# Both MLP positions of a slot in succession, in a fused kernel of top-k attention, an MLP and an expert layer

**Trace summary.** One profiled execution on the slowest core, in us unless ns is written; L12 is line 12 of the kernel. 1 busy time (PEld: TensorE's weight loads), 2 busy tenths in 40 slices (PEclk: granted clock), 3 DMA queues, 4 the chain that ended last, 5 costly groups with the idle time before them and its releaser, 6 DMA issues.

```text
span 1178.8 us, 24895 instructions
## 1 busy us (share of the span) xinstructions
PE 1105.8 (94%) x7703; PEld 873.2 (74%) x7703; DVE 924.5 (78%) x3453; ACT 739.0 (63%) x1817; POOL 603.5 (51%) x704
## 2 busy tenths in 40 slices
PE   5567899999999999999999999999999999999997
PEld 2344777777688778768877876888977788888886
DVE  6999999999999888999988899993168655536341
ACT  5667886787678567767856876873453444535331
POOL 5798887766766665776666567662000111111211
PEclk9877999999999999999999999999999999999999
DMA  7302011200002110000211000000071365326301
GB/s 244 88 9 64 8 26 26 51 25 7 7 16 54 26 45 16 7 8 16 62 24 40 16 7 7 23 9 1 18 286 32 135 230 193 135 84 229 138 29 42
DMA packets 84009, 73.06 MB, mean 62 GB/s; under 512 B 60518, under 2 KB 64614, under 8 KB 83888
## 3 DMA queue, kind: packets, MB, share of 16 engines
q1 hardware_dynamic: 77712, 56.11, 15.3%
q0 software_dynamic: 3520, 10.75, 2.7%
q10 hardware_dynamic: 2656, 4.74, 1.1%
HBM read 62.14 MB, written 10.22 MB: 61 GB/s over the span
## 4 chain that ended last, share of the span: by engine, by line
PE 81%; DVE 9%; issue 4%; ACT 3%; SPq 1%; DMA 0%; POOL 0%; ACTq 0%; DVEq 0%; POOLq 0%
PE mlp L713 21%; PE mlp L704 17%; PE pv_ps L681 6%; PE sc L652 6%; PE tp L661 4%; PE tp L849 4%; DVE top L1221 3%; PE tp L850 3%; PE tp L853 3%; PE sc L822 3%; PE sc L831 3%; PE sc L823 3%; DVE larger_of L1230 3%; PE prep_ps L625 2%; PE mlp L806 2%
## 5 line engine op out<-in xcount | busy, mean ns | idle before, releaser
L538 POOL TENSOR_TENSOR probs<-scores,probs 128x576 f32<-128x576 f32 x144 | 204.0, 1416 | 205.7 <-ACT probs L959 205.6
L713 PE MATMUL mlp<-g,wout 128*128 128x320 f32 (+1 forms) x1024 | 275.7, 412 | 0.0
L1221 DVE MAX8 top<-larger_of 128x8 f32<-128x288 f32 x576 | 247.0, 449 | 4.5 <-ACT negmax L966 2.0
L713 PEld LDWEIGHTS mlp<-g,wout 128*128 128x128 f32 x1024 | 185.8, 190 | 61.6 <-issue 19.5
L1230 DVE MATCH_REPLACE8 larger_of<-top,larger_of 128x288 f32<-128x288 f32 x432 | 189.2, 443 | 0.0
L704 PE MATMUL mlp<-x_h,win_h 128*128 128x256 f32 (+1 forms) x512 | 165.0, 322 | 12.0 <-ACT mlp L1032 10.1
L704 PE MATMUL mlp<-x_h,win_l 128*128 128x256 f32 (+1 forms) x512 | 152.6, 298 | 0.0
L704 PE MATMUL mlp<-x_l,win_h 128*128 128x256 f32 (+1 forms) x512 | 152.4, 298 | 0.0
L952 ACT COPY scores<-sc 128x288 f32<-128x288 f32 x288 | 102.9, 403 | 55.3 <-PE sc L652 47.6
L1221 DVE MAX8 top<-smaller_of 128x8 f32<-128x288 f32 x288 | 131.7, 457 | 0.0
L982 ACT COPY probs_t<-tp 128x640 f32<-128x640 f32 x144 | 98.8, 686 | 48.2 <-PE tp L662 46.7
(11 more groups left out here) (226 smaller groups left out, 2135.0 us busy)
## 6 DMA issues: line engine op xcount, KB each, us to landing
w_exp<-in_moe_w SPq DMA_DIRECT2D x16, 2048.0 KB, 13.2
raw_q<-in_q SPq DMA_DIRECT2D x64, 64.0 KB, 2.1
raw_k<-in_k SPq DMA_DIRECT2D x32, 128.0 KB, 2.3
vals<-in_v SPq DMA_DIRECT2D x32, 128.0 KB, 2.4
g<-in_moe_w_in SPq DMA_DIRECT2D x8, 512.0 KB, 5.0
wout<-in_moe_w_out SPq DMA_DIRECT2D x1, 4096.0 KB, 17.1
x_rows<-g ACTq DMA_DIRECT2D x12, 256.0 KB, 2.0
x_rows<-g ACTq DMA_DIRECT2D x8, 192.0 KB, 2.1
```

The lines of the kernel that those rows point to most:

```text
L538: pool.tensor_tensor(pr, scores[:, T % NSC, :], pr, ALU.subtract).then_inc(mask_done, 1)
L713: mm = pe.matmul(mlp_ps[bank_][:, 0:NB[blk]], wout[:, c, i * P:(i + 1) * P], g[:, c * NB[blk]:(c + 1) * NB[blk]], start=(c == 0), stop=(c ...
L1221: ins = dve.max(ranks(T, half, 8 * r, 8 * r + 8), folds(T, half))
```

**Timings so far.**

| | before |
|---|---|
| median of the runs | 1180.93 us |
| profiled execution | 1180.56 us, span 1178.8 us |
| TensorE matmuls busy | 1105.8 us (94%) |
| VectorE busy | 924.5 us (78%) |
| ScalarE busy | 739.0 us (63%) |
| GpSimd busy | 603.5 us (51%) |
| chain of waits that ended last | TensorE 81%, VectorE 9%, issue 4%, ScalarE 3% |

**Task.**

```python
scores = scale * np.matmul(q, k.transpose(0, 1, 3, 2))      # (4, 8, 576, 576), head width 64
kth = np.partition(scores, -32, axis=-1)[..., -32:-31]
scores = np.where(scores >= kth, scores, -1e9)
attn = np.exp(scores - scores.max(-1, keepdims=True))
attn = attn / (attn.sum(-1, keepdims=True) + 1e-9)
x = np.matmul(attn, v).transpose(0, 2, 1, 3).reshape(2304, 512)

h = x @ w_in                                                # 512 -> 2048
g = np.where(h > 0.0, h, np.exp(np.minimum(h, 0.0)) - 1.0)
x = g @ w_out                                               # 2048 -> 512

idx = argmax of the cosine logits over 8 experts; gate = its softmax weight
out[idx == e] = gate * (np.maximum(x[idx == e] @ w1[e], 0.0) @ w2[e])
```

**Patch.** On TensorE and on ScalarE position 1 of the MLP follows position 0 directly, ahead of the turn of the probabilities and of the second score half. On VectorE the combination of position 1 (of the slot before) moves forward within the slot, behind the first `larger`.

```diff
@@ TensorE, slot s
                 for step in mlp_steps(s, 0):
                     mlp(*step)
+                for step in mlp_steps(s, 1):
+                    mlp(*step)
                 back = s - 4
                 if 0 <= back < NT:
                     turn(back)
                 if G is not None:
                     score(G, 1)
-                for step in mlp_steps(s, 1):
-                    mlp(*step)
                 if nxt == 0 and t == 1:
                     prep(u + 1, 2)
                 if 0 <= back < NT and ends_group(back):
@@ VectorE, slot s
                 if s + 1 < NT and starts_group(s + 1):
                     larger(s + 1)
+                for step in mlp_steps(s - 1, 1):
+                    mlp(*step)
                 if old is not None:
                     chain.until(("without", old, 0, 1))
                     eight(old, 0, 2)
...
                 if s + 1 < NT and starts_group(s + 1) and not mixed(s + 1):
                     larger(s + 2)
-                for step in mlp_steps(s - 1, 1):
-                    mlp(*step)
```

**Estimate beforehand.** TensorE was taken to bound the kernel where the change acts. Product waits of 23, 2 and 4 us, row blocks 3, late scores 0 and VectorE -4 sum to +28 us, 1208 us; predicted 1207 us, 8 in 10 between 1190 and 1225.

**Effect.** Change in run time: +5.6%.

The kernel with the change takes 1247.06 us (median of four runs, 1245.6 to 1248.44 us) against 1181.03 us of the kernel before: a ratio of 1.0556, with a 95% interval of 1.0538 to 1.0574. It is 66 us slower; 1207 us were predicted.

What follows compares the result with a forecast made beforehand.

Steps and rivals of the forecast that it cites:

- the lost cover of the product: TensorE, transposes to product with the values: without work between, the product waits for ScalarE's copy; 23 us plus 2 us in the drain.
- the work itself stays the same: TensorE: the change alters only how much it waits, not its work; no time was put on the work.
- TensorE bounds the slots, so only its waits count: Where the change acts, TensorE is busy for 196.20 of 200 us, VectorE for 184.11, so TensorE's waits decide.
- In slots without a score half the product waits about 1 us, 25 us in all: About 27 slots: 24, mostly hidden, at 0.95 us make 23 us; three in the drain make 2 us.
- Where a score half stands between, it covers nearly all: 4 us: TensorE, slots with a score half between transposes and product: nearly all the wait is covered, perhaps 4 us in total.
- The wait of row blocks: Turned row block and next hidden chunk in one bank follow directly in half the cases: 8.3 us grows by some 3.
- VectorE's earlier combination of position 1 removes a wait or two, -4 us: VectorE: position 1's combination, moved earlier, removes a wait or two, about -4 us.
- Later score halves cost nothing, since the turn comes later too: VectorE gets delayed second score halves later, but the later turn gives that back: 0 us.
- The other side: ScalarE gets ahead, copies come almost at once, hidden chunks free banks earlier: about 1176 us; faster by over 0.2% got 0.09.

**Why the prediction was wrong: the direction held, the size did not.**

The prediction was +28 us, 1207 us; the kernel took 1247 us, 66 us more than the 1181 us of before. Its main step, the lost cover of the product, was right. What failed is the step by which the work itself stays the same: TensorE's matmuls, put at no change, were busy for 16.0 us longer, because more of them ran at half clock. Two waits were also sized too small, and a gain on VectorE didn't come.

The main cause of the 66 us is that the change put the turn of the probabilities directly ahead of the product that needs it. TensorE transposes, ScalarE must copy the result out of PSUM, and TensorE has nothing between to do. With the turn alone put back between the two MLP positions the kernel took 1196.23 us: 51 of the 66 us are back, 37 us of them as waits of the product and 11 us as shorter busy time of the matmuls. With the score half put back in its stead it took 1255.66 us.

- *TensorE bounds the slots, so only its waits count.* Right. The same instructions took 49.8 us more of waits and 16.0 us more of busy time, together 65.8 of the 67.4 us by which the profiled span grew. But "the work itself stays the same" missed that its speed need not: see the clock below.
- *In slots without a score half the product waits about 1 us, 25 us in all.* Right. The gaps ahead of such products are 0.94 us in the mean (32.8 us in 35 slots, of which 6.7 us in seven were there before): 26 us. The Trainium skill says (PSUM — Partial Sum Buffer, Engine vs sequencer instructions) that ScalarE's queue is strict FIFO and that matmuls start and complete in program order. The trace agrees: in a slot at 484 us the copy came only behind the Relu and the Exp of position 1, and the product started 0.10 us behind the copy.
- *Where a score half stands between, it covers nearly all: 4 us.* Mis-sized. The gaps ahead of the 45 such products are 0.28 us in the mean, 12.8 us in all (0.2 us before).
- *The wait of row blocks (turned finished rows, and the hidden chunk behind them) grows by 3 us.* Mis-sized: 11.2 us. Where a row block follows the second of two hidden chunks, it waits for VectorE to free the bank of the first. VectorE does so at the end of its slot, and the turn and the score half don't stand between any more: nine waits of 1.4 to 1.9 us. VectorE's moved combination may have a share: alone, on the kernel before, it raised these waits from 2.4 to 7.9 us; with the whole change they are 15.0 us. The schedule of another engine should have been laid beside the new order, not only ScalarE's.
- *The clock had no term.* This is the largest miss: the matmuls were busy for 16 us longer. The trace after has 41 us at half clock (1.2 instead of 2.4 GHz) between 130 and 850 us in nine drops, each during or up to 2.3 us behind a wait of 1.4 to 2.3 us at a row block; before it is 6.8 us. With the old order in the row blocks' slots alone the kernel took 1221.11 us, and 14 us were left at half clock; the waits that this took away, 13 us, are half of the 26 us, and matmuls that were busy for 10.7 us less are most of the other half. With dead transposes of the identity in nine of these waits the six drops behind them were gone, and the kernel, with more work in it, took 1237.19 us, 10 us less. At the 0.35 us for each us at half clock that this run shows, the 34 us that the change added are worth 12 us by estimate; by the matmuls' spacing at either clock (213 and 120 ns) it is 14 us. Another 2.7 us of the 16 fall behind the slots, where the trace after has one more stretch of 6.8 us at half clock. The Trainium skill describes (TensorE: Matmul & The Clock Gate, HAM oscillation — how this bites in real kernels) a kernel whose waits between bursts of matmuls take the clock down again and again. This trace agrees in kind, with nine drops at waits of 1.4 to 2.3 us, shorter than those of that kernel.
- *VectorE's earlier combination of position 1 removes a wait or two, -4 us.* Nothing of it shows. VectorE's wait for ScalarE's result in the slots is 17.4 us, and it was 17.8 us. With the old order on TensorE and ScalarE this part alone cost 12 us (1193.86 us).
- *Later score halves cost nothing, since the turn comes later too.* Nearly held, though not for that reason: with the turn back in its place and the row blocks' slots as before, the score half was still late, and 6.4 us were left (1188.63 us). The row blocks' waits, 6.3 us longer, are the largest part that shows; whether the late scores have a share of a few us is open.
- *The other side (ScalarE gets ahead, about 1176 us).* ScalarE got no further ahead where it counts: it can't copy transposes that TensorE hasn't made.

So 28 us were forecast where 66 came: the longer busy matmuls, in no term and nearly all of them clock, are 16 us of the difference, the products behind a score half 8.6 us (12.6 instead of 4), the row blocks 8.2 us (11.2 instead of 3), and the hope in VectorE 4 us.

**What to carry to other kernels.**

On an engine that is the bottleneck, independent work between a result and its use over another engine is not slack but cover: before two such blocks are brought together, write down for each pair of producer and consumer what stands between them after the move, and how long the other engine's queue takes to come round, with all it now has ahead. A wait of 1.4 to 2.3 us of TensorE can cost as much again in clock as in time (a wait of 1.85 us had 6.8 us at half clock behind it, about 2.4 us by the 0.35 us above); forecast it where such waits come, and look at the granted clock in the stretch behind them. A part of a change can cost more when it is put into the old order of the other engines than it gives in the new one (VectorE's part alone cost 12 us), so the parts' prices are not to be added.

**What the runs showed of the hardware that was not expected.**

The clock went down after single waits in a TensorE that was otherwise busy: 2.30 us of matmuls in 2.30 us at full clock, then a wait of 1.85 us, then 6.8 us at half clock, then full clock again. Not every such wait has a drop: nine of twelve did with the change, and with the turn put back five of twelve of 1.3 to 1.7 us. The waits of about 0.9 us ahead of the products did far less: with the turn left late and the score half put back, every one of the 80 products waited (73 us of gaps in all), and there were five drops between 130 and 860 us, 24 us in all: three at waits of 2.49 us behind row blocks, and only two at products' waits of 0.83 and 0.89 us. Filling a wait with 13 dead transposes kept the clock up in all six places where it had fallen.
